# Gated linear attention with two MLPs: the first chunk of a stretch moved among the MLP's tiles, and the last projection tile finished row block by row block

### Which function is being tuned?

```python
# attention with a decaying state, per batch and head
for t in range(S):
    state = alpha[:, :, t, :, None] * state + np.einsum('bhd,bhe->bhde', k[:, :, t], v[:, :, t])
    y[:, :, t] = np.einsum('bhd,bhde->bhe', q[:, :, t], state)
x = y.transpose(0, 2, 1, 3).reshape(B, S, 384)
# first MLP, d_ff 1024: gate from a 3-tap convolution over tokens
h = np.maximum(x @ w_in, 0.0)
conv_out[s] = sum(conv_w[k] * h_padded[s + k] for k in range(3))
x = (h * sigmoid(conv_out)) @ w_out
# second MLP, d_ff 1536, with a norm and a residual
xn = (x - mean) / sqrt(var + 1e-6) * g_ln
out = x + np.maximum(xn @ w_ch1, 0.0) @ w_ch2
```

### Which lines change?

For every stretch, the keys of chunk A are transposed beside the gate of tile 2 (ahead of projection tile 0), its scores come behind projection tile 6, and its outputs and update matmuls behind the projection's eviction. VectorE's state update becomes an item of its own, `state`, and with `x` stands behind `z` tile 0; of the inverses of chunk Bc two stand with the eviction and two behind `z` tile 1. In the first stretch the decays of Bc move from behind the eviction to behind projection tile 5, where all other stretches have them. The last tile of `proj2` runs its three products for one block of rows after the other, with a count after each block, and `res` waits for its own block alone.

```diff
-            plan += [("keep", 6), ("out", u), ("upd", u), ("x", u)] + behind[u]
+            plan += [("keep", 6), ("out", u), ("upd", u), ("state", u), ("x", u)] + behind[u]
...
-        beside = {("cx", CT - 1): [("sc", A), ("kt", A)] + inverses(Bc),
-                  ("turn", CT - 1): [("out", A), ("upd", A), ("x", A)],
+        beside = {("gate", LAG - 1): [("kt", A)],
+                  ("proj", FT1 - LAG): [("a", Bc)],
+                  ("proj", FT1 - 2): [("sc", A)],
+                  ("cx", CT - 1): [("out", A), ("upd", A)] + inverses(Bc)[:2],
+                  ("z", 0): [("state", A), ("x", A)],
+                  ("z", 1): inverses(Bc)[2:],
                   ("z", 2): [("qk", Bc)],
                   ("proj2", 1): [("a", Cc)],
                   ("proj2", 2): [("sc", Bc), ("kt", Bc)] + inverses(Cc),
-                  ("proj2", 3): [("out", Bc), ("upd", Bc), ("x", Bc)],
+                  ("proj2", 3): [("out", Bc), ("upd", Bc), ("state", Bc), ("x", Bc)],
...
-        if Bc < EARLY:
-            beside["cx", CT - 1].insert(2, ("a", Bc))
-        else:
-            beside["proj", FT1 - LAG] = [("a", Bc)]
...
-                    elif what == "upd":
+                    elif what == "state":
                         if has_update(n):
                             new_state(n)
...
-                        dve.wait_ge(acc2_done, tiles2(g, FT2))
+                        dve.wait_ge(rows_done, rows(g, n + 1))
...
+                if f == FT2 - 1:
+                    pe.wait_ge(zlo_done, tiles2(g, f + 1))
+                    for j in range(TPW):
+                        tokens = slice(j * P, (j + 1) * P)
+                        pe.matmul(ps_acc[j][:, 0:C], g_hi[:, f % LAG, tokens], hi[:, wcols], start=False, stop=False)
+                        pe.matmul(ps_acc[j][:, 0:C], g_hi[:, f % LAG, tokens], lo[:, wcols], start=False, stop=False)
+                        ins = pe.matmul(ps_acc[j][:, 0:C], g_lo[:, f % LAG, tokens], hi[:, wcols], start=False, stop=True)
+                        ins.then_inc(rows_done, 1)
+                    return
...
-                    ins = pe.matmul(ps_acc[j][:, 0:C], part, hi[:, wcols], start=False, stop=f == FT2 - 1)
-                ins.then_inc(acc2_done, 1)
+                    ins = pe.matmul(ps_acc[j][:, 0:C], part, hi[:, wcols], start=False, stop=False)
```

More of the change, by code:

```diff
@@ L156, in window @@
                   ("proj2", 6): [("sc", Cc), ("kt", Cc)] + inverses(An),
-                  ("proj2", 7): [("out", Cc), ("upd", Cc), ("x", Cc)],
+                  ("proj2", 7): [("out", Cc), ("upd", Cc), ("state", Cc), ("x", Cc)],
                   ("z", 11): [("qk", An)]}
-        if Bc < EARLY:
-            beside["cx", CT - 1].insert(2, ("a", Bc))
-        else:
-            beside["proj", FT1 - LAG] = [("a", Bc)]
         plan = []
@@ L335, in gated_attention_conv_mlp_kernel @@
         zlo_done = sem("zlo_done")
-        acc2_done = sem("acc2_done")
+        rows_done = sem("rows_done")
         out_ready = sem("out_ready")
```

### What did one profiled run look like?

How to read it: one execution, slowest core, us unless ns; L and a number is a source line. 1 busy time by engine, 2 the same in 40 slices (tenths; PEclk the granted TensorE clock), 3 DMA queues, 4 the chain that set the end, 5 groups by cost and what they waited for, 6 DMA issues and landing times.

```text
span 661.4 us, 12888 instructions
## 1 busy us (share of the span) xinstructions
PE 635.4 (96%) x5141; PEld 606.0 (92%) x5141; DVE 517.0 (78%) x952; ACT 235.5 (36%) x470; POOL 82.9 (13%) x109
## 2 busy tenths in 40 slices
PE   6999789999999999999999999999999999999997
PEld 5888779999999999999999999999999999999897
DVE  6888975789977899779977899779987899139513
ACT  2576432234322542225322443215422343215310
POOL 1566221100001000000001000110000000000000
PEclk9999989999999999999999999999999999999999
DMA  8942215530251212630253203621144201100010
GB/s 190 263 125 58 71 33 127 126 90 0 58 137 47 84 25 49 156 97 1 46 111 85 83 13 55 163 60 36 37 93 109 88 2 31 19 35 2 7 30 36
DMA packets 123237, 47.65 MB, mean 72 GB/s; under 512 B 86799, under 2 KB 122410, under 8 KB 123178
## 3 DMA queue, kind: packets, MB, share of 16 engines
q1 hardware_dynamic: 113696, 34.23, 23.1%
q10 hardware_dynamic: 9482, 12.60, 5.7%
HBM read 37.37 MB, written 4.72 MB: 64 GB/s over the span
## 4 chain that ended last, share of the span: by engine, by line
PE 72%; DVE 18%; ACT 5%; issue 4%; ACTq 0%; DVEq 0%; POOL 0%; POOLq 0%
PE bank L944 8%; PE bank L950 7%; PE bank L945 7%; PE bank L965 6%; PE bank L969 6%; PE bank L964 6%; DVE cv L722 4%; PE bank L924 4%; PE bank L828 4%; PE bank L925 3%; PE bank L929 3%; PE bank L854 3%; PE bank L903 2%; PE bank L905 2%; PE bank L904 2%
## 5 line engine op out<-in xcount | busy, mean ns | idle before, releaser
L594 ACT ACTIVATE g_hi<-bank 128x384 fp32r<-128x384 f32 x96 | 47.1, 491 | 175.1 <-PE bank L950 175.1
L944 PE MATMUL bank<-x_hi,w_ch_hi 128*128 128x384 f32 x288 | 101.6, 353 | 0.6 <-ACT x_hi L583 0.6
L945 PE MATMUL bank<-x_hi,w_ch_lo 128*128 128x384 f32 x288 | 97.7, 339 | 0.0
L722 DVE SCALAR_TENSOR_TENSOR cv<-h,small_t,cv 128x384 f32<-128x384 f32 x128 | 81.4, 640 | 20.7 <-ACT cv L571 13.4
L965 PE MATMUL bank<-w_ch_lo,g_hi 128*128 128x384 f32 x288 | 97.1, 337 | 0.0
L964 PE MATMUL bank<-w_ch_hi,g_hi 128*128 128x384 f32 x288 | 96.3, 334 | 0.0
L762 DVE SCALAR_TENSOR_TENSOR g_lo<-bank,g_hi 128x384 fp32r<-128x384 f32 x96 | 51.4, 542 | 53.3 <-ACT g_hi L594 53.3
L683 DVE RECIPROCAL k_main<-decay 128x128 f32<-128x128 f32 x88 | 74.4, 909 | 13.3 <-PE bank L840 10.6
L489 POOL TENSOR_SCALAR_AFFINE_SELECT sc<-sc 128x512 f32<-128x512 f32 x48 | 29.4, 636 | 407.4 <-ACT sc L545 407.4
L924 PE MATMUL bank<-g_hi,w_out_hi 128*128 128x384 f32 x192 | 66.6, 347 | 11.5 <-DVE g_hi L738 11.5
L950 PE MATMUL bank<-x_lo,w_ch_hi 128*128 128x384 f32 x288 | 66.6, 340 | 0.0
(11 more groups left out here) (115 smaller groups left out, 1114.3 us busy)
## 6 DMA issues: line engine op xcount, KB each, us to landing
a_in<-in_alpha_dram SPq DMA_DIRECT2D x72, 96.0 KB, 2.2
q_in<-in_q_dram SPq DMA_DIRECT2D x72, 96.0 KB, 2.3
k_in<-in_k_dram SPq DMA_DIRECT2D x72, 96.0 KB, 2.4
v_in<-in_v_dram SPq DMA_DIRECT2D x24, 192.0 KB, 3.0
scratch<-scratch SPq DMA_DIRECT2D x128, 36.0 KB, 2.0
out_dram<-scratch ACTq DMA_DIRECT2D x24, 192.0 KB, 2.5
scratch<-in_moe_w_ch_dram ACTq DMA_DIRECT2D x9, 384.0 KB, 3.6
k_in<-in_k_dram SPq DMA_DIRECT2D x6, 192.0 KB, 4.9
```

The lines of the kernel that those rows point to most:

```text
L722: nc.vector.scalar_tensor_tensor(out=cv[:, n % LAG, :], in0=h[:, tiles1(g, n) % NH, w + tap:w + tap + W], scalar=taps[:, tap, n:n + 1], in ...
L944: pe.matmul(dst, hi[:, wcols], x2_hi[:, c, :], start=c == 0, stop=False)
L945: pe.matmul(dst, lo[:, wcols], x2_hi[:, c, :], start=False, stop=False)
```

### How fast was the old version?

| | before |
|---|---|
| median of three runs | 663.43 us |
| profiled execution | 663.15 us, span 661.4 us |
| granted TensorE clock, mean | 0.997 |
| TensorE matmuls busy | 635.4 us (96%) |
| TensorE weight loads busy | 606.0 us (92%) |
| VectorE busy | 517.0 us (78%) |
| ScalarE busy | 235.5 us (36%) |
| GpSimd busy | 82.9 us (13%) |

### Did it help?

Change in run time: -1.3%.

The changed kernel takes 655.2 us, the median of four runs (654.54 to 655.38), against 663.43 us before: a ratio of 0.9874 (95% interval 0.9857 to 0.9891), 8.2 us less. Predicted were 658.4 us and a range of 656.3 to 661.8. The profiled execution took 654.54 us, the fastest of the four, with a span of 652.6 us and a mean granted clock of 0.997, as before. So the two spans differ by 8.8 us (661.4 and 652.6), 0.6 us more than the medians.

What follows compares the result with a forecast made beforehand. The prediction took TensorE to set the pace where the change acts. Gains of 4.1 + 0.3 + 1.1 + 0.5 = 6.0 us, less 1 us for the masks, gave 658.4 us, range 656.3 to 661.8.

Steps and rivals of the forecast that it cites:

- the end of the kernel: After the last matmul: row blocks let VectorE begin two of three final operations earlier, 1.1 of 1.67 us goes.
- the border to the last stretch: End of the stretch before last: the same wait as at the kernel's end, may give 0.5 us more.
- its keys: First stretch, four key transposes just before projection tile 0: hidden where TensorE would have waited, 0.59 us.
- its decays: First stretch, decay transposes: may fill part of one TensorE stop, 0.3 us.
- TensorE sets the pace where the change acts: Where the change acts: TensorE is the pacing engine, stopped in front of the first projection by VectorE's rounded gate product.
- the scores were counted as nothing: Behind projection tile 6: scores (1.09 us) only swap places with outputs and update, as tile 7 did not wait; no gain.
- the commonest wait: First projection, seven later stretches: fourteen stops for VectorE's rounded gate product, 10.7 us of weight-load idle, 0.76 us each.
- the worth of the keys in the later stretches: Before projection tile 0: four key transposes hidden in TensorE's wait, 0.59 us a stretch; seven stretches including the first, 4.1 us.
- Nothing was counted for outputs and update behind the projection: Projection's eviction: outputs (0.79 + 0.87 us) and update (0.60 us) cover it in place of scores and keys; no gain.
- The 1 us taken off for late masks: After the scores: masks must be ready 1.57 + 0.79 us later, two copies and two masks take about 2.3 us.
- The fear that VectorE, busy from 241 to 253 us, would push every gate product back: Seven stretches: with ScalarE's key copy, later gate products slip; 0.6 us at tile 6, 0.4 us at masks; time 664.5 us.

### Why was the prediction right in direction and too small?

Faster was right, and so was the end of the kernel: two of three last operations no longer wait for the last matmul. With the last tile by row blocks alone the kernel took 1.3 us less, where 1.1 us was forecast at the end and 0.5 us at the border to the last stretch. The end gave 1.0 us and the border 0.2 us (from the stretch's first hidden tile to its first projection tile, 7.19 us became 6.99).

The main cause of the 8.2 us is the first stretch, with 5.0 us: with its old order alone put back in the changed kernel, the time was 660.22 instead of 655.2 us. The prediction had given it 0.59 us for its keys and 0.3 us for its decays. The step that failed is the first sentence, that TensorE sets the pace where the change acts. In the first stretch, after the projection, it was a chain through the other engines: TensorE transposed the keys behind the projection, ScalarE copied them last of seven operations that it had begun at 86.2 us (the copy took 0.63 us, to 89.6 us), only then could TensorE transpose the decays of the next chunk (a wait of 1.95 us), and VectorE, idle for 2.31 us, scanned them, inverted the results (3.38 us) and came to the attention output's rest late; the query and key transposes waited for that. Moving the keys of that stretch alone took 1.9 us off (661.6 us). Moving its decays too took another 2.1 us (659.52 us), because 1.9 us of VectorE's work went into a wait of VectorE's. The other 1.0 us of the stretch came with the scores, outputs, state and split inverses in their new places. The reason why the scores were counted as nothing, that projection tile 7 did not wait, holds in the later stretches only: in the first it waited 1.44 us. The trace shows the last waits there gone (1.44 us at tile 7, now filled by the scores, and 1.04 us before the query transposes), but how the 1.0 us divides among these moves wasn't tried.

The wait was to be seen beforehand. The view of waits of the kernel before had a line for the decay transposes behind ScalarE's copy of the keys, 1.9 us at once in the first stretch, and the diff moved both of these items. The sum went by the commonest wait, that for the gate product, and priced the decays' move by what TensorE does in it.

Mis-sized was the worth of the keys in the later stretches. The forecast took 0.59 us each, as the chain of waits shows the four transposes. The row of weight loads, which paces TensorE here, holds them for 0.42 us, and 0.32 to 0.42 us a stretch is what came: 2.3 us for six stretches instead of 3.5 (the step into the last stretch was 0.62 us, of which the row blocks gave 0.2). The Trainium skill, page "Perfetto Trace Analysis", section "Identifying the Most-Contended Engine", says that the busy share of matmuls is not a good measure of how close TensorE is to its limit, and names the share of peak arithmetic and the busy share of the weight loads instead. In this trace too the two rows differ: the matmuls' row has 0.66 us for the four transposes and the weight loads' 0.42.

Nothing was counted for outputs and update behind the projection, as they would cover its eviction in place of scores and keys. That held, and it is a condition of what the keys win: with only the keys of the later stretches moved, which left the scores alone there, the kernel gained 0.9 us instead of 2.3 us, as TensorE then waited 0.28 us in each of six stretches for VectorE's part of the eviction. With outputs and update there that wait does not occur.

The 1 us taken off for late masks did not come up: no wait for the masks stands in the trace after. Two copies and two masks were taken to need about 2.3 us, the sum of their times, but they overlap: in the third stretch the first copy begins at 237.33 us, the last mask ends at 239.35 us, and the products that read them begin at 239.67 us. The fear that VectorE, busy from 241 to 253 us, would push every gate product back did not come true either: the stop at tile 6 stayed at 0.66 us. But VectorE's reserve shrank. Its idle time ahead of the later chunks' inverses (10.6 us over nine waits for key transposes) fell to 0.9 us, six waits for the queries' transfers are new (8.8 us in all), and once TensorE now waits 0.33 us for keys that VectorE scales (at 269.8 us).

A second explanation of the gain, that the stretch of low clock was moved off TensorE's critical work, is refuted. With the first stretch's order of before the clock fell in the one trace at 91 us and in another at 79 us, and both began the query transposes at the same time (99.43 and 99.39 us). And the changed kernel, where it fell at 79 us too, is 5.0 us faster than the second of these.

### What carries over to other kernels?

Read the waits of a stage that runs only once, or runs otherwise than the rest (here a branch for one chunk), one by one: the chain around a single wait of 2 us there was worth 4.0 us, and filling the small waits of six steady stretches 2.3 us. What such a wait delays on the next engine counts beside it. For each item that moves, follow who waits for it on all engines, not only what its own engine saves; and ask of the items that leave a place what they had covered there. Price an item on TensorE by its slot in the row of weight loads where these run back to back.

### What did the runs show of the hardware?

VectorE's rounding copy of a gate tile (L738, 128x384) takes 0.36 us, but twice in the first stretch it took 1.84 and 1.86 us, and each time GpSimd's subtraction of a weight piece (L482) was running. VectorE, kernel before:

```profile
73.25 3.00 DVE L722 SCALAR_TENSOR_TENSOR cv<-h,small_t,cv 128x384 f32<-128x384 f32 x2
...
76.75 1.84 DVE L738 CAST g_hi<-cv 128x384 fp32r<-128x384 f32 x1
...
80.94 0.36 DVE L738 CAST g_hi<-cv 128x384 fp32r<-128x384 f32 x1
...
82.39 1.86 DVE L738 CAST g_hi<-cv 128x384 fp32r<-128x384 f32 x1
```

GpSimd, kernel before:

```profile
73.27 1.85 POOL L482 TENSOR_TENSOR w_ch_lo<-scratch,w_ch_hi 128x768 fp32r<-128x768 f32 x1 [9.94 <-ACT w_ch_hi L530]
76.42 1.96 POOL L482 TENSOR_TENSOR w_ch_lo<-scratch,w_ch_hi 128x768 fp32r<-128x768 f32 x1 [1.31 <-ACT w_ch_hi L530]
81.80 2.24 POOL L482 TENSOR_TENSOR w_ch_lo<-scratch,w_ch_hi 128x768 fp32r<-128x768 f32 x1 [3.43 <-ACT w_ch_hi L530]
```

GpSimd's ends lie at 78.38 and 84.04 us, the copies' at 78.59 and 84.25: both copies end 0.2 us after it. The two operations of the convolution at 73.25 us (L722) took 3.00 us, where the next two of the kind took 1.33, beside the subtraction of 73.27 us. The copies are what TensorE waited for at 78.65 and 84.31 us (2.97 and 1.44 us). The Trainium skill, page "SBUF — State Buffer", section "Who interferes with whom", says that VectorE and GpSimd share one pair of ports under an exclusive lock, that a copy or cast of VectorE can need it, and that the later one waits for the whole of the other's instruction. The trace agrees for both copies; moving the subtraction away wasn't tried. It stayed so in the changed kernel, where the first of the two waits is still 2.98 us.

TensorE's clock did not fall at the same place in all traces of much the same order. In some, the changed kernel among them, it fell to the lower level (1.2 GHz) about 79 us into the span, within a microsecond of the end of a wait of 2.96 to 2.98 us. In the kernel before it did not fall there but at about 91 us, 1.5 us after a wait of 2.16 us had ended. With keys and decays of the first stretch moved it did not fall at all (mean 1.000). In the first stretch's old order it fell ahead of a wait of TensorE for VectorE, which took up the loss. In the changed kernel it did not: tile 6 of the projection began at 82.07 us without a wait, 0.74 us later than in the trace without a low clock (81.33 us). So some of the gain may be lost there. How much wasn't measured.
